# First expert's weight remainders and sink values placed elsewhere in a fused attention and two-stage mixture-of-experts kernel

**Profile.** The page is one execution under the profiler, slowest core; times in us unless marked ns, Lnnn a source line. Parts: engine busy times, 40 slices in busy tenths (PEclk is TensorE's granted clock), DMA queues, the critical chain, the costliest instruction groups (busy, mean ns, idle before and its releaser), DMA issues.

```text
span 1031.9 us, 24044 instructions
## 1 busy us (share of the span) xinstructions
PE 983.0 (95%) x5907; PEld 784.6 (76%) x5911; DVE 485.3 (47%) x1715; ACT 483.8 (47%) x1166; POOL 237.3 (23%) x355
## 2 busy tenths in 40 slices
PE   7999999997899999999999999789999999999995
PEld 4777777774688888888888888558888888888884
DVE  4687787878456334562546632735111151111141
ACT  5778888784346234363535533415222252222251
POOL 2134343432012111311222311211111121212211
PEclk7899999998999999999999999899999999999998
DMA  5233333353663311542345511057111151111110
GB/s 183 73 116 126 104 114 124 113 185 110 234 225 114 120 42 42 185 150 86 102 139 197 184 45 32 17 203 286 44 49 41 41 177 67 41 41 41 41 43 1
DMA packets 45124, 110.36 MB, mean 107 GB/s; under 512 B 5932, under 2 KB 6812, under 8 KB 45088
## 3 DMA queue, kind: packets, MB, share of 16 engines
q1 hardware_dynamic: 36064, 86.91, 24.8%
q0 software_dynamic: 8880, 22.43, 6.0%
q10 hardware_dynamic: 144, 0.60, 0.2%
HBM read 86.32 MB, written 25.46 MB: 108 GB/s over the span
## 4 chain that ended last, share of the span: by engine, by line
PE 80%; DVE 7%; ACT 5%; issue 5%; DMA 1%; SPq 1%; DVEq 1%; ACTq 0%; POOL 0%; POOLq 0%
PE y_ps L1011 10%; PE y_ps L1013 10%; PE y_ps L1012 10%; PE h_ps L1011 10%; PE h_ps L1012 9%; PE h_ps L1013 9%; PE hT_ps L1078 4%; PE attn_out L368 3%; PE scores L317 3%; PE turned L344 2%; PE x_ps L996 2%; ACT probs L465 2%; PE g_ps L1058 2%; PE attn_misc L395 2%; DVE scores L576 2%
## 5 line engine op out<-in xcount | busy, mean ns | idle before, releaser
L1011 PE MATMUL h_ps<-slots,xhi 128*128 (+1 forms) x440 | 181.4, 412 | 5.5 <-DVE xlo L1163 5.2
L1011 PE MATMUL y_ps<-slots,hThi 128*128 x440 | 181.6, 413 | 3.9 <-DVE hTlo L1218 3.9
L1012 PE MATMUL y_ps<-slots,hThi 128*128 x440 | 174.5, 396 | 0.0
L1013 PE MATMUL y_ps<-slots,hTlo 128*128 x440 | 174.4, 396 | 0.0
L1012 PE MATMUL h_ps<-slots,xhi 128*128 (+1 forms) x440 | 174.3, 396 | 0.0
L1013 PE MATMUL h_ps<-slots,xlo 128*128 (+1 forms) x440 | 174.0, 395 | 0.0
L1111 ACT ACTIVATE hid<-h_ps 128x512 f32<-128x512 f32 x110 | 65.9, 599 | 193.6 <-PE h_ps L1013 193.6
L1218 DVE TENSOR_TENSOR hTlo<-hT_ps,hThi 128x512 fp32r<-128x512 f32 x110 | 70.9, 686 | 181.4 <-ACT hThi L1142 181.4
L1163 DVE TENSOR_TENSOR xlo<-x_ps,xhi 128x512 fp32r<-128x512 f32 x57 | 39.4, 691 | 240.6 <-ACT xhi L1117 236.6
L1137 ACT ACTIVATE yrow<-y_ps,paybuf 128x512 f32<-128x512 f32 x55 | 37.9, 688 | 218.4 <-PE y_ps L1013 218.4
L862 DVE TENSOR_TENSOR slots<-staging,slots 128x1024 f32 (+1 forms) x96 | 113.3, 1238 | 6.3 <-ACT slots L856 3.8
(11 more groups left out here) (188 smaller groups left out, 1526.7 us busy)
## 6 DMA issues: line engine op xcount, KB each, us to landing
staging<-in_w SPq DMA_DIRECT2D x48, 1024.0 KB, 5.9
xin<-bucket SPq DMA_DIRECT2D x57, 256.0 KB, 2.7
raw<-in_qk SPq DMA_DIRECT2D x24, 520.0 KB, 3.4
values<-in_v SPq DMA_DIRECT2D x24, 256.0 KB, 3.6
bucket<-zeros POOLq DMA_DIRECT2D x10, 264.0 KB, 3.2
bucket<-zeros SPq DMA_DIRECT2D x6, 264.0 KB, 2.8
paybuf<-bucket POOLq DMA_DIRECT2D x55, 8.0 KB, 2.1
consts<-in_consts ACTq DMA_DIRECT2D x1, 584.0 KB, 5.9
```

The source lines that it names most:

```text
L1011: pe.matmul(out, lhs_hi[:, c, :], hi, start=(start and k == 0), stop=False, skip_group_check=True)
L1012: pe.matmul(out, lhs_hi[:, c, :], lo, start=False, stop=False, skip_group_check=True)
L1013: mm = pe.matmul(out, lhs_lo[:, c, :], hi, start=False, stop=(stop and k == len(chunks) - 1), skip_group_check=True)
```

**Old kernel.**

- time, median of 3 runs: 1032.53 us (1031.65 to 1032.76)
- time of the profiled execution: 1033.39 us
- its span: 1031.9 us
- TensorE matmul busy: 983.0 us (95%)
- VectorE busy: 485.3 us (47%)
- ScalarE busy: 483.8 us (47%)
- mean granted TensorE clock: 0.977

**Computes.**

```python
scores = np.where(is_sink | in_window, scale * (q @ k.T), -1e9)
a = exp(scores - max); a = a / (sum(a) + 1e-9); x = a @ v
for layer in (1, 2):
    logits = x @ w_gate            # layer 2 also adds modality_bias[modality_id]
    e_idx = argmax(logits); gate_w = softmax(logits)[e_idx]
    for e in range(8):
        mask = e_idx == e
        out[mask] = gate_w[mask, None] * (maximum(x[mask] @ w1[e], 0) @ w2[e])
    x = out
```

**Modification.** The remainders of the first expert's first matrix (4 pieces) are taken in steps -3 to 0 of the closing walk, in place of 0 to 3. Those of its second matrix (4 pieces) are taken at the start of the first expert iteration on VectorE, after the tile table, in place of steps 4 to 7. The sink values of batches two to four are split one batch at a time, at steps 9, 13 and 17 on ScalarE and 10, 14 and 18 on VectorE.

```diff
+LO_STEP = -3
...
-            if isinstance(b, int) and b == 0 and s in (2, 9):
+            if isinstance(b, int) and b == 0 and s in (2, 9, 13, 17):
                 act.wait_ge(vsink_loaded, 16 * H)
-                batches = slice(0, 1) if s == 2 else slice(1, B)
+                batches = slice(s // 4 - 1 if s > 2 else 0, s // 4 if s > 2 else 1)
                 for rows in (low, mid):
                     last = nc.scalar.copy(vsink[rows, batches, :], vsink_raw[:, batches, :])
                 last.then_inc(vsink_hi, 1)
...
-            if s in (3, 10) and isinstance(b, int) and b == 0:
-                dve.wait_ge(vsink_hi, 1 if s == 3 else 2)
-                batches = slice(0, 1) if s == 3 else slice(1, B)
+            if s in (3, 10, 14, 18) and isinstance(b, int) and b == 0:
+                at = (s - 1) // 4 - 1 if s > 3 else 0
+                dve.wait_ge(vsink_hi, at + 1)
+                batches = slice(at, at + 1)
...
-            if isinstance(b, int) and b == B and 0 <= s < ST:
-                stream.split_lo(nc.vector.tensor_tensor, dve, 0, 0, s)
+            if isinstance(b, int) and b == B and LO_STEP <= s < LO_STEP + NW1:
+                stream.split_lo(nc.vector.tensor_tensor, dve, 0, 0, s - LO_STEP)
...
-                pool.wait_ge(vsink_split, 2)
+                pool.wait_ge(vsink_split, B)
...
         def iteration(t, h, y, g):
+            if gating and isinstance(t, int) and t == 0:
+                for k in range(NW1, ST):
+                    stream.split_lo(nc.vector.tensor_tensor, dve, 0, 0, k)
```

**Predicted.** Attention was taken as bound by a TensorE, VectorE and ScalarE loop, its close by the last blocks' gating chain, later tiles by TensorE. Gains 0.9 + 1.1 + 1.0 = 3.0 us gave 1029.5 us, range 1026.8 to 1031.9.

**After the run.** Change in run time: -0.22%.

The changed kernel takes 1030.41 us (median of 20 runs, 1027.76 to 1033.71) against 1032.64 us for the kernel before (20 runs, 1028.99 to 1035.15): ratio 0.9978, 95% interval 0.9968 to 0.9988, so 2.2 us faster. The profiled execution took 1029.83 us, its span is 1028.3 us against 1031.9 us before. Of these 3.6 us, 1.1 us are not the change's, as the table further down shows.

A forecast was written before the change was run, and what follows sets the result against it.

The forecast's parts named there:

- Sinks' split: First batch of attention: splitting the sink values in thirds was to gain 1.1 us, plus 1.0 us from TensorE's clock.
- The stall's part: First batch: 2.3 us lost between two steps' highest scores; thirds mostly fit in their steps' slack, so 1.1 us sooner.
- The clock's part: Behind the first batch's three-batch step: a shorter stall may spare TensorE part of the halved clock, counted as 1 us.
- The first matrix's remainder pieces among the last scores: Last score steps: pieces meet a VectorE idle for only 0.71 us, so these steps and the fillers come about 1.0 us later.
- The cap of 1.88 us: Close of attention: filler matmuls end only 1.88 us before the last block's rank matmul, so no more can be won there.
- The choice itself: Last block's choice of expert: without three second-matrix pieces (3.7 us) straight ahead of it, it comes up to 3.7 us sooner.
- Net of the close: Close of attention: the 1.88 us cap less about 1.0 us of delay in the last scores, 0.9 us sooner.
- What is won before the tiles reaches the end whole: After the first expert tiles TensorE alone sets the pace, so gains or losses before them should reach the end whole.
- Second-matrix pieces behind the table: VectorE after the tile table: four pieces take 4.9 us in an idle stretch of 6.58 us and cost nothing.

**Why the prediction was right, and which of its terms were off.**

The forecast was 1029.5 us, 3.0 us faster; measured were 1030.41 us and 2.2 us. The direction and the two sources were right.

The main cause of the gain is twofold. Splitting the sinks' values one batch at a time took 1.5 us off by itself (ratio 0.9985, interval 0.9972 to 0.9998), and taking the second matrix's four remainder pieces out of the close of attention took 2.3 us off by itself (ratio 0.9978, interval 0.9967 to 0.9988). The change gets less than their sum of 3.8 us since it also moved the first matrix's four pieces: among the last scores these cost 1.5 us and bring nothing clear. A halved TensorE clock took another 0.9 us in the first tile, with the second matrix's pieces moved alone as well, so that loss is already in their 2.3 us. A kernel with these two gains and without the first matrix's move was not run.

The prediction's terms one by one, against seven traces and five timed variants:

- Sinks' split, forecast 2.1 us, of it 1.1 us for the stall and 1.0 us for the clock behind it (for which the forecast gave no row). The stall's part held: the step with the three batches fell from 4.53 to 2.14 us and the two later ones grew by 0.43 and 0.68 us, net 1.3 us. The clock's part was over-sized. The dip at 40 to 48 us did go (granted clock 0.64 to 1.00), but another came at 56 to 64 us (1.00 to 0.79), and on the average of the traces 0.4 us is left of it (1.7 us in all, less 1.3).
- The first matrix's remainder pieces among the last scores, forecast to delay them by 1.0 us. They delay them by 1.5 us, in all four traces that have them (25.79 to 25.81 us against 24.28). The forecast went by one idle time of 0.71 us for all of them. Only two of the pieces stand ahead of a highest score: the second cost 0.27 us, as it met that idle time; the first cost 1.26 us, all of its 1.22 us, as VectorE's 0.69 us of idle time in that step lies ahead of it. This is the step that was mis-sized the most surely.
- The cap of 1.88 us that the fillers (matmuls on zeros that keep TensorE busy) set on the close of attention. The mechanism held: in the changed kernel the rank matmul of the last block starts straight behind the fillers, and with 8 fillers in place of 16 it comes with the choice of expert. But the close won 2.8 us, not 1.88. Most of the rest comes behind the rank: the last of the second matrix's remainder pieces (1.22 us) had also stood between the choice and the use of the ranks, and from the rank matmul to the known ranks it takes 1.65 us now and took 2.37. The choice itself came 3.6 us sooner behind the last score, as forecast (up to 3.7 us).
- Net of the close, forecast 0.9 us: up to the known ranks it is 1.3 us (44.94 to 43.65 us from the 20th block's rows), two misses that partly cancel, and by luck. One trace doesn't fix it: two more with the same close give 43.37 and 44.37 us, so 1.1 us on the average of the three.
- What is won before the tiles reaches the end whole: this failed for 0.9 us of it. The fillers ahead of the first tile ran at a halved clock for a part before (granted clock 0.80 on average; 7.07 us of work took 8.75 us) and so happened to last until the first rows came. Now they run at full clock and end 1.99 us early; the clock then falls to half (1.2 GHz) for the first products. With 8 more fillers the products run at full clock and the stretch is 8.36 us as before. Of TensorE's clock the Trainium skill says, on the page "TensorE: Matmul & The Clock Gate", section "What's actually happening", that the slow clock is the default state, and activity releases it. The traces here agree, in that the kernel with 0.26 us of idle time kept the granted clock at 1.00 and the changed kernel with 1.99 us fell to 0.50; one kernel with 1.91 us did not fall, as told at the end.
- Second-matrix pieces behind the table cost nothing: right. With and without them the first to the second tile's remainder takes 8.24 us.

On the traces' averages that is 1.7 us for the sinks' split and 1.1 us for the close, less 0.9 us where the clock falls in the first tile and some 0.15 us between the known ranks and the first tile's remainder: about 1.8 us, against 2.2 us timed (interval 1.2 to 3.3 us).

The larger lead of the one profile (3.6 us in span) misleads: 1.1 us of it stands in the rows before the change acts.

**What to carry to other kernels.**

Work that can wait belongs in an idle stretch that the timeline shows to be longer than it, as 4.6 us of pieces in 6.5 us of idle time here; work put into a pipeline's steps can cost its full length if the engine's idle time differs from step to step or lies ahead of the place where the work is put (of two pieces of 1.22 us one cost 1.26 us, the other 0.27 us), so look at each step and not at the best one. When the chain ahead of filler matmuls is shortened, look at how many are still needed: they can become the limit themselves, or end too early and leave idle time in which the clock may drop for the first real products. Before sizing a term from two profiles, subtract the stretches in which the kernels are the same.

**What was not expected of the hardware.**

The clock of TensorE does not follow idle time alone. With the remainders moved alone, TensorE was idle for 1.91 us before the first tile's transposes and kept the full clock through the first products (8.24 us); with the second matrix's pieces alone it was idle for 1.87 us and fell to half (9.30 us). Timeline of TensorE, the first pair of rows from the one, the second from the other:

```profile
259.23 0.66 PE L997 MATMUL x_ps<-consts,xin 128*128 128x128 f32 x4 [1.91 <-DMA xin<-bucket]
...
261.69 0.40 PE L1013 MATMUL h_ps<-slots,xhi 128*128 128x512 f32 x1
```

```profile
257.82 0.66 PE L997 MATMUL x_ps<-consts,xin 128*128 128x128 f32 x4 [1.87 <-DMA xin<-bucket]
...
260.55 0.63 PE L1013 MATMUL h_ps<-slots,xhi 128*128 128x512 f32 x1
```

TensorE's instructions there are the same. What decides between them was not tested. The Trainium skill tells on the page "TensorE: Matmul & The Clock Gate", section "What's actually happening", that the monitor's phase is not tied to the kernel's start, so that the same kernel shows different numbers of slow matmuls from run to run. That would fit both this and the 26.69 to 28.64 us that the seven traces take to their first block's rows, but no run here isolates it.
